# Another order for the first two groups of the first MLP, and W2 casts one by one between the squares

## The chip, the cores and the metric

The kernel runs on one core of one Trainium2 chip. The metric is device microseconds of one execution, the median of several runs.

## What is computed

The reference is a linear-attention recurrence with a decay per channel, followed by two MLPs over its output (batch 4, 8 heads, 768 tokens, head size 48; 3072 tokens of width 384; hidden width 2048):

```python
for t in range(S):                                   # per batch and head, state is D x D
    cur = einsum('bhd,bhe->bhde', u * k[t], v[t])
    y[t] = einsum('bhd,bhde->bhe', r[t], state + cur)
    state = w[..., None] * state + einsum('bhd,bhe->bhde', k[t], v[t])
x = y.transpose(0, 2, 1, 3).reshape(B * S, H * D)
h = x @ w_in;  g = h * tanh(softplus(h));  x = g @ w_out     # first MLP
h = maximum(x @ w_in2, 0);  out = h * h @ w_out2             # second MLP
```

## The kernel before, in words

**Tiles and steps.** The sequence is cut into 6 tiles of 128 steps; a tile holds 128 tokens of each of the 4 batches, 512 tokens in all. Per tile there are 16 *units*, one for each batch b and pair of heads p; `(j, u)` is unit u of tile j, and `u = 4 b + p`. A unit has a first half on TensorE (`unit_first`: two score matmuls, L1042, and the matmul of the state's increment, L1046) and a last half (`unit_last`: the matmul with the state, L1065, not in tile 0, and the two with the masked scores, L1070). VectorE works between them: `mask_scores` (L823) turns the scores into `at_sb`, without which the last half can't go on, and `update_state` (L835) adds the increment. When a batch's four units are through, VectorE adds the diagonal part (`take_y`, L806), TensorE transposes the result (`transposes`, L1016), ScalarE rounds it (`round_x`, L515) and VectorE takes the remainder (`rest_x`, L812). Before its first unit, a batch is loaded into one of two ring buffers; VectorE scales its r and k (`make_hats`, L787 and L788), GpSimd (`batch`, L426, L430, L432) forms the products r k u and scales k by token, VectorE sums the products (`diag_sum`, L796), and GpSimd (`batch_end`, L442) multiplies v by these sums.

**The MLPs.** Every float32 operand is split into a rounded part and a remainder, and each product is three matmuls of 128x512. Of the 16 slices f of 128 hidden channels, an `up_step` takes 9 matmuls (L1088 to L1090) into one of two banks, and a `down_step` 9 (L1101 six times, L1105 three times) into the accumulators. Slices go in groups of four. In the first MLP, ScalarE reads an up step's bank twice (`gate`: silu L544, tanh L545); after four gates it loads another function table (L570), does four arctangents (`arc`, L551) and four sines (`sin`, L557), loads the first table again (L575) and, when VectorE has multiplied (`gated`, L855), rounds (`round_g`, L525); VectorE takes the remainders (`rest_g`, L863). A gate of the next group overwrites what `rest_g` reads, so it waits for it. An up step waits until the bank's last reader is done (`h_used`, or `act_done` in the second MLP), a down step for `g_round` and `g_rest`.

**Weights.** Slices of W1 arrive by DMA in seven staging slots; ScalarE rounds slice f (`split_weights`, L500) and GpSimd, or VectorE for slices 0 and 1, takes the remainder (L402). SyncE reloads a slot (`reload_w1`) when its remainder is taken; its queue is in order, and load (1, 2) stands behind the reload of slice 11, which waits for the remainder of slice 4. Slices of W2 arrive in six slots; VectorE rounds them during the first MLP's last tile (`round_w2`, L781) and GpSimd takes the remainders. The second MLP's squares are ScalarE's relu (L584) and VectorE's product (`squared`, L872).

**Order.** Each engine runs a program written out by hand; semaphores tie them together. TensorE does tile j's MLP while it does the units of tiles j + 1 and j + 2: group i's down steps stand each between the halves of a unit, ahead of them are the up steps of group i + 1. The first two groups of tile 0 are written out apart (`first_up` and the rows around it on TensorE, `mlp1_group(0, 0, ...)` on ScalarE, `for u in range(1, AHEAD)` on VectorE). On VectorE tile 0's remaining groups run inside a loop on the chip, which begins with tile 0:

```python
def is_start(n):
    return isinstance(n, int) and n == 0
...
with dve.Fori(0, TILES - 2) as j:
    mlp1_tile(j)
```

TensorE, ScalarE and GpSimd have `mlp1_tile(0)` in front of a loop from 1.

## Time and profile before

| | us |
|---|---|
| median of 3 runs (lowest, highest) | 987.65 (986.63, 988.21) |
| the profiled execution | 988.16 |
| its span in the profile | 986.4 |
| TensorE busy | 961.7 (97%) |
| ScalarE busy | 490.9 (50%) |
| VectorE busy | 398.6 (40%) |
| GpSimd busy | 289.7 (29%) |

The span goes from the first to the last record of the profiled execution; its own time is 1.8 us longer. PE is TensorE, ACT ScalarE, DVE VectorE, POOL GpSimd, SPq the DMA queue of SyncE. A row's duration includes an instruction's way through its engine, so rows of one engine overlap; what a step costs in a stream is read from start to start.

### The profile page before, as it was taken

To read this page: it belongs to the slowest core of one execution; us is meant where nothing else is said; L and a number is where in the kernel's file an instruction comes from. 1 tells how busy PE (TensorE), PEld (TensorE's weight loads), DVE (VectorE), ACT (ScalarE), POOL (GpSimd) and SP (SyncE) were. 2 spreads that over 40 slices of the span, in tenths; PEclk is the share of its full clock that TensorE was granted. 3 is DMA by queue.
4 is the path that set the end of the run, shared out by engine and by line. 5 is a ranking of instruction groups with operands and counts; after the bars stand their busy time and mean duration, and the time that the engine had idled before them with its cause. 6 is when DMAs were issued, how large, how long until landed. Compare 5 with 4: busy or idle time off the path is not lost.

```text
span 986.4 us, 13325 instructions
## 1 busy us (share of the span) xinstructions
PE 961.7 (97%) x4642; PEld 791.0 (80%) x4642; DVE 398.6 (40%) x803; ACT 490.9 (50%) x847; POOL 289.7 (29%) x234
## 2 busy tenths in 40 slices
PE   5988999999999999999999989999999999999998
PEld 4877888888888888888887867888888888888887
DVE  5644655555555545555323742311312213113111
ACT  2336765755666676657578743323333233323322
POOL 4456611111212211111000544533333333333332
PEclk9997999999999999999999989999999999999999
DMA  7314111111211111111020220000000000000000
...
DMA packets 9539, 46.27 MB, mean 47 GB/s; under 512 B 1184, under 2 KB 1312, under 8 KB 6432
## 3 DMA queue, kind: packets, MB, share of 16 engines
...
q14 instruction: 15, 0.12, 0.0%
HBM read 41.09 MB, written 4.72 MB: 46 GB/s over the span
## 4 chain that ended last, share of the span: by engine, by line
PE 91%; DVE 2%; ACT 2%; POOL 2%; issue 1%; DMA 1%; DVEq 0%; POOLq 0%; ACTq 0%
PE acc L1101 25%; PE h L1088 13%; PE h L1089 13%; PE h L1090 13%; PE acc L1105 12%; PE y_ps L1070 4%; PE a_ps L1042 4%; PE a_ps L1046 3%; PE y_ps L1065 2%; PE y_ps L1016 1%; PE h L1046 1%; POOL w_sb L402 1%; DVE w_sb L781 1%; PE acc L1070 1%; DMA ring<-loads 1%
## 5 line engine op out<-in xcount | busy, mean ns | idle before, releaser
L1101 PE MATMUL acc<-g_sb,w_sb 128*128 128x512 f32 x1152 | 300.9, 396 | 0.0
L1101 PEld LDWEIGHTS acc<-g_sb,w_sb 128*128 128x128 f32 x1152 | 211.0, 188 | 41.7
L1088 PE MATMUL h<-x_sb,w_sb 128*128 (+1 forms) x576 | 231.9, 403 | 7.2 <-DVE hidden L872 4.8
L1089 PE MATMUL h<-x_sb,w_sb 128*128 (+1 forms) x576 | 227.4, 395 | 0.0
L1090 PE MATMUL h<-x_sb,w_sb 128*128 (+1 forms) x576 | 227.3, 395 | 0.0
L410 POOL TENSOR_TENSOR g_sb<-hidden,g_sb 128x512 fp32r<-128x512 f32 x96 | 123.4, 1287 | 248.0 <-ACT g_sb L525 248.0
L872 DVE SCALAR_TENSOR_TENSOR hidden<-h,hidden 128x512 f32<-128x512 f32 x96 | 66.3, 692 | 298.5 <-ACT hidden L584 282.2
L584 ACT ACTIVATE hidden<-h 128x512 f32<-128x512 f32 x96 | 57.4, 598 | 252.1 <-PE h L1090 252.1
L1105 PE MATMUL acc<-g_sb,w_sb 128*128 128x512 f32 x576 | 162.8, 390 | 0.4
L525 ACT ACTIVATE g_sb<-hidden 128x512 fp32r<-128x512 f32 x192 | 117.7, 626 | 82.8 <-PE acc L1105 53.4
L1088 PEld LDWEIGHTS h<-x_sb,w_sb 128*128 128x128 f32 x576 | 110.2, 191 | 29.8 <-issue 8.0
L1090 PEld LDWEIGHTS h<-x_sb,w_sb 128*128 128x128 f32 x576 | 110.0, 191 | 23.8
L1105 PEld LDWEIGHTS acc<-g_sb,w_sb 128*128 128x128 f32 x576 | 107.8, 188 | 24.8 <-POOL g_sb L410 1.8
L1089 PEld LDWEIGHTS h<-x_sb,w_sb 128*128 128x128 f32 x576 | 110.2, 191 | 21.6
L544 ACT ACTIVATE hidden<-h 128x512 f32<-128x512 f32 x96 | 57.5, 599 | 102.7 <-PE h L1090 87.9
L442 POOL TENSOR_TENSOR dv_sb<-ring,du_sb 128x384 f32<-128x384 f32 x22 | 24.4, 1110 | 274.3 <-DVE y_sb L806 268.6
L823 DVE TENSOR_TENSOR at_sb<-a_ps,mask 128x128 f32<-128x128 f32 x88 | 25.7, 292 | 147.7 <-PE a_ps L1046 124.9
L855 DVE SCALAR_TENSOR_TENSOR hidden<-hidden 128x512 f32<-128x512 f32 x96 | 59.9, 687 | 36.5 <-ACT hidden L557 36.0
L863 DVE TENSOR_TENSOR g_sb<-hidden,g_sb 128x512 fp32r<-128x512 f32 x96 | 70.6, 795 | 5.1 <-ACT g_sb L525 5.0
L402 POOL TENSOR_TENSOR w_sb<-ring,w_sb 128x768 fp32r<-128x768 f32 x16 | 31.5, 1990 | 102.6 <-DVE w_sb L781 102.6
L545 ACT ACTIVATE hidden<-h 128x512 f32<-128x512 f32 x96 | 57.0, 594 | 0.0
L1070 PE MATMUL y_ps<-ring,at_sb 128*128 128x48 f32 x336 | 50.8, 276 | 2.5 <-DVE at_sb L823 2.5
...
## 6 DMA issues: line engine op xcount, KB each, us to landing
...
x_sb<-loads SPq DMA_DIRECT2D x1, 1152.0 KB, 11.4
...
```

Source lines behind the costliest of these rows:

```text
L410: nc.gpsimd.tensor_tensor(g_sb[:, i, 1, :], c_sb[:, i, :], g_sb[:, i, 0, :].bitcast(F32), ALU.subtract).then_inc(g_rest, 1)
L525: nc.scalar.activation(g_sb[:, i, 0, :], c_sb[:, i, :], ACT.Copy).then_inc(g_round, 1)
L544: nc.scalar.activation(c_sb[:, i, :], h_ps[f % 2][:, :], ACT.Silu)
L855: nc.vector.scalar_tensor_tensor(out=c_sb[:, i, :], in0=t_sb[:, i, :], scalar=ROOT_HALF, in1=c_sb[:, i, :], op0=ALU.add, op1=ALU.mult).the ...
L863: nc.vector.tensor_tensor(g_sb[:, i, 1, :], c_sb[:, i, :], g_sb[:, i, 0, :].bitcast(F32), ALU.subtract).then_inc(g_rest, 1)
L872: nc.vector.scalar_tensor_tensor(out=c_sb[:, i, :], in0=h_ps[f % 2][:, :], scalar=0.0, in1=t_sb[:, i, :], op0=ALU.max, op1=ALU.mult).then_ ...
L1070: op = nc.tensor.matmul(y[:, h * HD:(h + 1) * HD], at_sb[:, u % 2, i, :], loaded(j, b)[:, VN0 + h * HD:VN0 + (h + 1) * HD], start=tile0, s ...
L1088: nc.tensor.matmul(h_ps[i][:, :], wt[0], xs[0], start=k == 0, stop=False)
L1089: nc.tensor.matmul(h_ps[i][:, :], wt[0], xs[1], start=False, stop=False)
L1090: op = nc.tensor.matmul(h_ps[i][:, :], wt[1], xs[0], start=False, stop=k == KT - 1)
L1101: nc.tensor.matmul(acc[c][:, :], w_sb[:, part, f, DM + c * P:DM + (c + 1) * P], g_sb[:, i, 0, :], start=f == 0 and part == 0, stop=False)
L1105: return nc.tensor.matmul(acc[c][:, :], w_sb[:, 0, f, DM + c * P:DM + (c + 1) * P], g_sb[:, i, 1, :], start=False, stop=f == FT - 1)
```

## The change

In the first two groups of tile 0:

- GpSimd takes the remainders of slices 2, 3 and 4 ahead of `batch_end(1, 0)` (before: 2 and 3 behind it), those of 5 and 6 behind `batch(1, 1)`, and 7 behind `batch_end(1, 1)` (before: 4 to 7 there).
- TensorE does up steps 4 and 5 one unit earlier each, sets down step 0 between the halves of unit (1, 7), shifts the remaining down steps by one unit, and does the last half of unit (1, 11) behind up step 8.
- ScalarE rounds products of group 0 between its sines and between the gates of group 1 (`first_groups`), and rounds W1 slices at other places.
- VectorE multiplies and takes remainders slice by slice between the masks and state updates of units (1, 6) and (1, 7), and does `diag_sum(1, 2)` last.

In the last tile of the first MLP, VectorE casts W2 slices 8 to 11 each behind a square, not all four ahead of them.

```diff
@@ -467,13 +467,14 @@
                 batch_end(0, b)
                 if b < BATCH - 1:
                     batch(*((0, 3), (1, 0))[b - 1])
+            for f in range(W1_DVE, 5):
+                split_weights(w1_stage, w1_in, f)
             batch_end(1, 0)
-            for f in range(W1_DVE, 4):
+            batch(1, 1)
+            for f in (5, 6):
                 split_weights(w1_stage, w1_in, f)
-            batch(1, 1)
             batch_end(1, 1)
-            for f in range(4, W1_EARLY - 1):
-                split_weights(w1_stage, w1_in, f)
+            split_weights(w1_stage, w1_in, 7)
             batch(1, 2)
             batch_end(1, 2)
             split_weights(w1_stage, w1_in, W1_EARLY - 1)
@@ -557,12 +558,12 @@
                 nc.scalar.activation(t_sb[:, i, :], t_sb[:, i, :], ACT.Sin, scale=2.0,
                                      bias=math.pi / 4).then_inc(sine, 1)
 
-            def mlp1_group(j, i, passed=None, when=1, slices=()):
+            def mlp1_group(j, i, passed=None, slices=()):
 
                 group = range(GROUP * i, GROUP * (i + 1))
                 for m, f in enumerate(group):
                     gate(j, f)
-                    if passed and m == when:
+                    if passed and m == 1:
                         round_x(*passed)
                     if m < len(slices):
                         for n in slices[m]:
@@ -575,6 +576,43 @@
                 nc.scalar.preload_act_table_set("silu_and_others")
                 for f in group:
                     round_g(j, f)
+
+            def first_groups():
+
+                for f in range(GROUP):
+                    gate(0, f)
+                    if f < GROUP - 1:
+                        split_weights(w1_stage, w1_in, 5 + f)
+                round_x(1, 0)
+                nc.scalar.preload_act_table_set("trig_and_small")
+                for f in range(GROUP):
+                    arc(0, f)
+                sin(0, 0)
+                sin(0, 1)
+                sin(0, 2)
+                round_g(0, 0)
+                sin(0, 3)
+                round_g(0, 1)
+                nc.scalar.preload_act_table_set("silu_and_others")
+                gate(0, 4)
+                round_g(0, 2)
+                gate(0, 5)
+                round_g(0, 3)
+                split_weights(w1_stage, w1_in, 8)
+                gate(0, 6)
+                round_x(1, 1)
+                split_weights(w1_stage, w1_in, 9)
+                gate(0, 7)
+                nc.scalar.preload_act_table_set("trig_and_small")
+                for f in range(GROUP, 2 * GROUP):
+                    arc(0, f)
+                for f in range(GROUP, 2 * GROUP):
+                    sin(0, f)
+                nc.scalar.preload_act_table_set("silu_and_others")
+                for f in range(GROUP, 2 * GROUP):
+                    round_g(0, f)
+                for f in range(10, 13):
+                    split_weights(w1_stage, w1_in, f)
 
             def relu_step(j, f, rounds=True):
                 t = FT * j + f
@@ -619,13 +657,12 @@
                     round_x(0, b - 1)
             round_x(0, BATCH - 1)
             act.sem_inc(acc_free, KT)
-            mlp1_group(0, 0, (1, 0), GROUP - 1, ((5,), (6,), (7,)))
-            split_weights(w1_stage, w1_in, 8)
+            first_groups()
 
             def mlp1_tile(j):
-                for i in range(GROUPS - 1):
-                    slices = (((9,), (10,), (11,), (12,)), ((13,), (14,), (15,)), ())[i] if is_start(j) else ()
-                    mlp1_group(j, i + 1, batch_at(j, i)[1], slices=slices)
+                for i in range(1 if is_start(j) else 0, GROUPS - 1):
+                    slices = ((13,), (14,), (15,)) if is_start(j) and i == 1 else ()
+                    mlp1_group(j, i + 1, batch_at(j, i)[1], slices)
                 if last_tile(j):
                     for f in range(GROUP):
                         relu_step(j + 1, f, f > 0)
@@ -911,22 +948,30 @@
             take_y(0, BATCH - 1)
             rest_x(0, BATCH - 1)
             dve.wait_ge(state, 2 * UNITS)
-            for u in range(1, AHEAD):
+            for u in range(1, 6):
                 mask_scores(1, u)
                 update_state(1, u - 1)
                 if u == PAIRS:
                     take_y(1, 0)
                     rest_x(1, 0)
-                if u != PAIRS + 1:
+                if u < PAIRS:
                     prepare_batch(1, u)
-                if u == AHEAD - 2:
-                    for f in range(GROUP):
-                        gated(0, f)
-            for f in range(GROUP):
-                rest_g(0, f)
-            update_state(1, AHEAD - 1)
+            gated(0, 0)
+            gated(0, 1)
+            mask_scores(1, 6)
+            update_state(1, 5)
+            rest_g(0, 0)
+            gated(0, 2)
+            mask_scores(1, 7)
+            rest_g(0, 1)
+            gated(0, 3)
+            update_state(1, 6)
+            rest_g(0, 2)
+            update_state(1, 7)
+            rest_g(0, 3)
             take_y(1, 1)
             make_hats(1, 2)
+            diag_sum(1, 2)
 
             def mlp1_tile(j):
                 for i in range(GROUPS):
@@ -951,14 +996,18 @@
                     for k in range(2 * i, min(2 * i + 2, KT)) if last_tile(j) else ():
                         round_x2(TILES, k, 0)
                         rest_x2(TILES, k, 0)
-                    if last_tile(j) and i:
+                    if last_tile(j) and tile is j and i:
                         for m in range(GROUP):
                             round_w2(GROUP * (i - 1) + m)
                     for f in range(GROUP * group, GROUP * (group + 1)):
                         if last_tile(j) and tile is not j:
                             squared(tile, f)
+                            round_w2(GROUP * (i - 1) + f)
                         else:
                             gated(tile, f)
+                    if is_start(j) and i == 0:
+                        for f in range(GROUP, 2 * GROUP):
+                            rest_g(j, f)
                     if now:
                         mask_scores(*units[3])
                         if keeps_state(*units[2]):
@@ -969,7 +1018,7 @@
                         if keeps_state(*units[3]):
                             update_state(*units[3])
                         take_y(*now)
-                    if not (last_tile(j) and tile is not j):
+                    if not (last_tile(j) and tile is not j) and not (is_start(j) and i == 0):
                         for f in range(GROUP * group, GROUP * (group + 1)):
                             rest_g(tile, f)
 
@@ -1149,13 +1198,14 @@
                 unit_first(1, f + 2)
             first_up(GROUP - 1)
             transposes(1, 0)
-            for u in (4, 5):
+            first_up(GROUP)
+            unit_last(1, 4)
+            unit_first(1, 5)
+            first_up(GROUP + 1)
+            for u in (5, 6):
                 unit_last(1, u)
                 unit_first(1, u + 1)
-            first_up(GROUP)
-            unit_last(1, 6)
-            unit_first(1, 7)
-            first_up(GROUP + 1)
+            down_step(0, 0)
             unit_last(1, 7)
 
             def mlp1_tile(j, last):
@@ -1178,8 +1228,17 @@
                         else:
                             pe.wait_ge(w_rest_pool, f - W1_DVE + 1)
                         up_step(MLP2 if tile is not j and last and m >= 2 else MLP1, tile, f)
+                        if is_start(j) and i == 1 and m == 0:
+                            unit_last(1, 3 * PAIRS - 1)
                         if passed and m == max(skip, 1):
                             transposes(*passed)
+                    if is_start(j) and i == 0:
+                        for m in range(1, GROUP):
+                            unit_first(1, 2 * PAIRS + m - 1)
+                            down_step(0, m)
+                            unit_last(1, 2 * PAIRS + m - 1)
+                        unit_first(1, 3 * PAIRS - 1)
+                        continue
                     for m in range(GROUP):
                         if now:
                             unit_first(now[0], PAIRS * now[1] + m)
```

What it makes of the order, in the listed programs. VectorE around units (1, 5) to (1, 7), before (L835 `update_state`, L806 `take_y`, L812 `rest_x`, L823 `mask_scores`, L796 `diag_sum(1, 2)`, L855 `gated`):

```order
L835 SCALAR_TENSOR_TENSOR st_sb<-st_sb,pw_sb,a_ps 48x48 x2
L806 TENSOR_TENSOR y_sb<-y_ps,dv_sb 128x384
L812 TENSOR_TENSOR x_sb<-y_ps,x_sb 128x3x128
L823 TENSOR_TENSOR at_sb<-a_ps,mask 128x128
L823 TENSOR_TENSOR at_sb<-b_ps,mask 128x128
L835 SCALAR_TENSOR_TENSOR st_sb<-st_sb,pw_sb,a_ps 48x48 x2
L823 TENSOR_TENSOR at_sb<-a_ps,mask 128x128
L823 TENSOR_TENSOR at_sb<-b_ps,mask 128x128
L835 SCALAR_TENSOR_TENSOR st_sb<-st_sb,pw_sb,a_ps 48x48 x2
L796 TENSOR_REDUCE du_sb<-dq_sb 128x8
L855 SCALAR_TENSOR_TENSOR hidden<-hidden 128x512 x4
L823 TENSOR_TENSOR at_sb<-a_ps,mask 128x128
```

And now, from the mask of unit (1, 5) on (L860 `mask_scores`, L872 `update_state`, L892 `gated`, L900 `rest_g`):

```order
L860 TENSOR_TENSOR at_sb<-a_ps,mask 128x128
L860 TENSOR_TENSOR at_sb<-b_ps,mask 128x128
L872 SCALAR_TENSOR_TENSOR st_sb<-st_sb,pw_sb,a_ps 48x48 x2
L892 SCALAR_TENSOR_TENSOR hidden<-hidden 128x512 x2
L860 TENSOR_TENSOR at_sb<-a_ps,mask 128x128
L860 TENSOR_TENSOR at_sb<-b_ps,mask 128x128
L872 SCALAR_TENSOR_TENSOR st_sb<-st_sb,pw_sb,a_ps 48x48 x2
L900 TENSOR_TENSOR g_sb<-hidden,g_sb 128x512
L892 SCALAR_TENSOR_TENSOR hidden<-hidden 128x512
L860 TENSOR_TENSOR at_sb<-a_ps,mask 128x128
L860 TENSOR_TENSOR at_sb<-b_ps,mask 128x128
L900 TENSOR_TENSOR g_sb<-hidden,g_sb 128x512
```

`diag_sum` no longer stands ahead of the four products; two products now stand ahead of the mask of unit (1, 6), and the rest are spread.

GpSimd from `batch_end(0, 3)` on, before (L442 `batch_end`, L402 a remainder of W1, L426 to L432 `batch`):

```order
L442 TENSOR_TENSOR dv_sb<-x_sb,du_sb 128x384
L442 TENSOR_TENSOR dv_sb<-ring,du_sb 128x384
L402 TENSOR_TENSOR w_sb<-x_sb,w_sb 128x768 x2
L426 TENSOR_TENSOR dq_sb<-ring 128x384
L430 TENSOR_TENSOR ring<-ring,pt_sb 128x512
L432 TENSOR_TENSOR dq_sb<-dq_sb,u_sb 128x384
L442 TENSOR_TENSOR dv_sb<-ring,du_sb 128x384
L402 TENSOR_TENSOR w_sb<-x_sb,w_sb 128x768 x4
```

And now:

```order
L442 TENSOR_TENSOR dv_sb<-x_sb,du_sb 128x384
L402 TENSOR_TENSOR w_sb<-x_sb,w_sb 128x768 x3
L442 TENSOR_TENSOR dv_sb<-ring,du_sb 128x384
L426 TENSOR_TENSOR dq_sb<-ring 128x384
L430 TENSOR_TENSOR ring<-ring,pt_sb 128x512
L432 TENSOR_TENSOR dq_sb<-dq_sb,u_sb 128x384
L402 TENSOR_TENSOR w_sb<-x_sb,w_sb 128x768 x2
L442 TENSOR_TENSOR dv_sb<-ring,du_sb 128x384
L402 TENSOR_TENSOR w_sb<-x_sb,w_sb 128x768
```

Three remainders have moved ahead of `batch_end(1, 0)`, and two ahead of `batch_end(1, 1)`.

VectorE at the end of the first MLP's last tile, before (L781 cast of W2, L872 `squared`):

```order
L855 SCALAR_TENSOR_TENSOR hidden<-hidden 128x512 x4
L863 TENSOR_TENSOR g_sb<-hidden,g_sb 128x512 x4
L781 CAST w_sb<-ring 128x768 x4
L872 SCALAR_TENSOR_TENSOR hidden<-h0,hidden 128x512
L872 SCALAR_TENSOR_TENSOR hidden<-h1,hidden 128x512
L872 SCALAR_TENSOR_TENSOR hidden<-h0,hidden 128x512
L872 SCALAR_TENSOR_TENSOR hidden<-h1,hidden 128x512
L872 SCALAR_TENSOR_TENSOR hidden<-h0,hidden 128x512
```

And now (L818 cast, L909 `squared`):

```order
L892 SCALAR_TENSOR_TENSOR hidden<-hidden 128x512 x4
L900 TENSOR_TENSOR g_sb<-hidden,g_sb 128x512 x4
L909 SCALAR_TENSOR_TENSOR hidden<-h0,hidden 128x512
L818 CAST w_sb<-ring 128x768
L909 SCALAR_TENSOR_TENSOR hidden<-h1,hidden 128x512
L818 CAST w_sb<-ring 128x768
L909 SCALAR_TENSOR_TENSOR hidden<-h0,hidden 128x512
L818 CAST w_sb<-ring 128x768
L909 SCALAR_TENSOR_TENSOR hidden<-h1,hidden 128x512
L818 CAST w_sb<-ring 128x768
```

Each square but the first has one cast ahead of it. The order of `rest_g` for slices 4 to 7 on VectorE is the same in both programs: behind `take_y(1, 2)`.

## Rows read from the trace of the kernel before

**Rows 1.** Who waited for whom, TensorE, 140 us to the end: total, times, longest.

```profile
PE h L1088 <- DVE hidden L872: 4.8, 1, 4.8
PE h L1088 <- ACT hidden L545: 0.6, 1, 0.6
```

**Rows 2.** Timeline of TensorE, first groups: start, duration, line, shapes, [idle before, releaser].

```profile
69.93 0.49 PE L1016 MATMUL y_ps<-ident,y_sb 128*128 128x128 f32 x3
72.24 0.46 PE L1065 MATMUL y_ps<-st_sb,ring 112*128 112x96 f32 x2 [1.82 <-DVE x_sb L812]
...
84.10 0.36 PE L1065 MATMUL y_ps<-st_sb,ring 112*128 112x96 f32 x2
...
88.01 0.77 PE L1088 MATMUL h<-x_sb,w_sb 128*128 128x512 f32 x1 [1.82 <-ACT hidden L545]
...
95.24 0.37 PE L1042 MATMUL a_ps<-ring 48*128 48x128 f32 x1
```

**Rows 3.** Busy time by window, all engines; granted TensorE clock is third from the end.

```profile
88.01:93.83 5.82, 5.82 (x16) 4.60 (x17) 3.54 (x7) 2.53 (x5) 4.02 (x3) 0.52 0.43 177
109.24:118.05 8.81, 8.81 (x43) 7.00 (x42) 5.21 (x9) 6.11 (x11) 4.42 (x5) 1.00 0.36 136
```

**Rows 4.** Timeline of the DMA queue: issue of load (1, 2).

```profile
72.81 0.38 SPq L303 DMA_DIRECT2D ring<-loads  x1
```

**Rows 5.** Timeline of GpSimd, 70 to 80 us.

```profile
70.50 7.13 POOL L402 TENSOR_TENSOR w_sb<-x_sb,w_sb 128x768 fp32r<-128x768 f32 x4
78.67 1.00 POOL L426 TENSOR_TENSOR dq_sb<-ring 128x384 f32<-128x384 f32 x1 [1.04 <-DMA ring<-loads]
```

**Rows 6.** Timeline of VectorE, 82 to 90 us.

```profile
82.02 0.55 DVE L796 TENSOR_REDUCE du_sb<-dq_sb 128x8 f32<-128x384 f32 x1 [3.59 <-POOL dq_sb L432]
82.48 2.49 DVE L855 SCALAR_TENSOR_TENSOR hidden<-hidden 128x512 f32<-128x512 f32 x4
...
85.41 0.55 DVE L835 SCALAR_TENSOR_TENSOR st_sb<-st_sb,pw_sb,a_ps 48x48 f32<-48x48 f32 x2
...
89.11 0.56 DVE L806 TENSOR_TENSOR y_sb<-y_ps,dv_sb 128x384 f32<-128x384 f32 x1
```

**Rows 7.** Timeline of ScalarE, 75 to 86 us.

```profile
75.00 2.17 ACT L557 ACTIVATE hidden<-hidden 128x512 f32<-128x512 f32 x4
...
83.20 2.44 ACT L525 ACTIVATE g_sb<-hidden 128x512 fp32r<-128x512 f32 x4 [4.72 <-DVE hidden L855]
```

**Rows 8.** Timeline of TensorE, last tile of the first MLP.

```profile
578.50 0.39 PE L1090 MATMUL h<-x_sb,w_sb 128*128 128x512 f32 x1
583.67 0.77 PE L1088 MATMUL h<-x_sb,w_sb 128*128 128x512 f32 x1 [4.78 <-DVE hidden L872]
...
590.15 1.52 PE L1101 MATMUL acc<-g_sb,w_sb 128*128 128x512 f32 x6
```

**Rows 9.** Timeline of VectorE, last tile of the first MLP.

```profile
577.76 5.17 DVE L781 CAST w_sb<-ring 128x768 fp32r<-128x768 f32 x4
582.85 1.28 DVE L872 SCALAR_TENSOR_TENSOR hidden<-h,hidden 128x512 f32<-128x512 f32 x2
```

**Rows 10.** Timeline of GpSimd, 43 to 60 us.

```profile
43.26 0.83 POOL L442 TENSOR_TENSOR dv_sb<-x_sb,du_sb 128x384 f32<-128x384 f32 x1 [0.75 <-DVE y_sb L806]
...
57.82 1.61 POOL L430 TENSOR_TENSOR ring<-ring,pt_sb 128x512 f32<-128x512 f32 x1
```

**Rows 11.** Timeline of VectorE, 44 to 60 us.

```profile
44.31 0.68 DVE L787 TENSOR_TENSOR ring<-ring,pw_sb 128x512 f32<-128x512 f32 x1
...
46.69 0.29 DVE L823 TENSOR_TENSOR at_sb<-a_ps,mask 128x128 f32<-128x128 f32 x1 [0.27 <-PE h L1046]
...
56.79 1.50 DVE L787 TENSOR_TENSOR ring<-ring,pw_sb 128x512 f32<-128x512 f32 x1
58.21 1.77 DVE L788 TENSOR_TENSOR ring<-ring,pi_sb 128x512 f32<-128x512 f32 x1
```

**Rows 12.** Timeline of TensorE: last half of unit (0, 14).

```profile
48.56 0.98 PE L1070 MATMUL acc<-x_sb,at_sb 128*128 128x48 f32 x4
```

## The prediction

> **What bounds the kernel now.** I read first who waits for whom on TensorE. From 140 us to the end it waits only twice, 4.8 us for a square on VectorE and 0.6 us for a gate [rows 1]. So TensorE's stream is the path that sets the end, nearly everywhere without a hole, and a microsecond that it loses in tile 0 arrives at the end whole. The places to look at are its holes and the stretches at its low clock.
>
> Then its timeline [rows 2]. At 72.24 it has waited 1.82 us for `rest_x` of batch (1, 0). The last half of unit (1, 6) begins at 84.10; from there to up step 6 at 88.01 only one more last half runs, since the mask of (1, 7) and then gates 4 and 5 are late. Behind each hole the clock is down: from 88.01 to 93.83 the granted clock is 0.52, about 1.2 GHz, while from 109.24 to 118.05 it is 1.00, that is 2.4 GHz [rows 3].
>
> Why the gates are late is read backward over four engines. ScalarE had finished the sines at 77.2 and waits 4.72 us, to 83.20, for the products [rows 7]. VectorE has them to do from 82.48, and sat idle before 82.02 for GpSimd, because `diag_sum(1, 2)` stands ahead of them [rows 6]. GpSimd began batch (1, 2) at 78.67, when its load had landed [rows 5]. That load was issued at 72.81 [rows 4]: the queue held it until GpSimd had taken the remainder of slice 4, and the four remainders 4 to 7 only began at 70.50 [rows 5].
>
> The other wait: up step 1 of tile 6's group is done just after 578.50, and the next up step starts at 583.67, released by a square [rows 8]. VectorE made four casts, 5.17 us from 577.76, ahead of that square [rows 9].
>
> **Part 1, the first two groups: the loss removed.** From the transposes at 69.93 to unit (1, 12) at 118.05 there are 48.1 us [rows 2, 3]. The work in it at the high clock: four up steps and one set of transposes take 8.81 us [rows 3], so 2.12 for an up step with 0.35 for the transposes; a down step has as many matmuls. Between 95.24 and 109.24 four down steps with both halves of a unit each take 14.0 us [rows 2, 3], so the two halves of a unit take 1.4. Added up: 14.0, 8.8, four more up steps 8.5, two more sets of transposes 0.7, three pairs of halves 4.2, a last half 0.45: 36.6 us. Lost in this stretch are 11.5 us, of which the two holes are 5.5 and the low clock the rest. All of it goes: up step 4 now fills the first hole; slice 4 is done 25 us earlier, so the load of batch (1, 2) waits only for the units of (1, 0); and the products stand ahead of `diag_sum`.
>
> **What is late next** are three waits; slice 12's unit is the common end.
> - Mask (1, 6) now stands behind products 0 and 1. The first sine is done at about 75.6 and each takes 0.54 [rows 7], a product 0.63 [rows 6]; so they end at 76.9, or 77.7 if GpSimd's last operation of batch (1, 2) is in the way. TensorE has the scores at 77.3 and the mask takes 0.5; then the state update, 0.55, holds the next scores [rows 6]. Wait 0.5 to 1.2; I take 0.9.
> - `take_y(1, 1)` has on VectorE three updates, four remainders, two products, a mask and itself ahead of the transposes, about 6.5 us from the end of mask (1, 6); TensorE has 6.1 us of work meanwhile. Wait 0 to 0.9; I take 0.5.
> - The last half of unit (1, 11) now runs behind up step 8. `rest_g` of slice 4 still stands behind `take_y(1, 2)`, which waits for that last half: the condition that would put it ahead is true only for a plain integer, and on VectorE tile 0's number is a loop register. From that last half, TensorE has 2.45 us (up step 9, transposes) to up step 10, which needs gate 8: update 0.55, `take_y` 0.56, remainder 0.63, gate 1.1 [rows 6, 7] and four hand-overs, 3.1 in all. So 0.7 us, and up to 1.8 more if GpSimd is in a remainder of slices 10 to 12, 1.78 each [rows 5]. I take 1.2.
>
> With 0.2 for refilling TensorE, 2.8 us of new waits (bounds 1.2 and 4.8). Part 1 gives 8.7.
>
> **Part 1, a new cost earlier.** GpSimd was idle from 44.1, after `batch_end(0, 3)` [rows 10]; now it takes slices 2, 3 and 4 there, 1.78 each. VectorE starts `make_hats(1, 0)` at 44.31, 0.68 an operation [rows 11]. What such operations do beside GpSimd's is seen at 58.21: 1.77 instead of 0.68, ended 0.55 after GpSimd's operation did (59.43) [rows 10, 11]. So an operation of two SBUF inputs waits for GpSimd's to end. Laid out for 44.31: first hat 45.9 to 46.5, second 48.2 to 48.9, then `rest_x` and mask (0, 14), which ended at 47.18 before [rows 11] and now ends at 49.85. TensorE took it at 48.56 [rows 12]: 1.3 us late, and 0.1 more for mask (0, 15). The whole program behind shifts by 1.4. If instead both only slowed each other as the pair at 56.79 did, 3.3 us for both [rows 11], the hats would be over at 47.6 and nothing would wait. Bounds 0 and 1.6; I take 1.4, since the ends of the single rows fit it.
>
> The Trainium skill says the same of the mechanism, and it speaks against this change: by its page SBUF — State Buffer, section "SBUF: two separate sides", VectorE and GpSimd hold one pair of ports for a whole instruction, and the other blocks fully. The rows at 58.21 and 57.82 agree, with 1.77 us. By that rule the sum below holds; by plain slowing it would be 1.4 us less.
>
> **Part 2, the casts.** Square 0 starts at 577.76 instead of the casts [rows 9] and takes 0.69, so it is done at 578.45, ahead of TensorE's 578.73. Square 1 needs its relu, not the casts, and has 2 us of room. From 578.73 to 590.15 are 11.4 us [rows 8] for two up steps, 4.2: the wait of 4.8 and the low clock behind it (2.3) go, 7.2 us. What moves back: casts 10 and 11 now wait for squares 2 and 3, and those for relus behind down steps 12 and 13; the last remainder on GpSimd then ends some 9 us after TensorE leaves the up steps, and the first remainder of a product of the second MLP is queued behind it, 1.5 us before TensorE needs it. I cost that at nothing; without the cover it is the excess over 1.5.
>
> **Sum.** 8.7 - 1.4 + 7.2 = 14.5 us. The profiled execution took 988.16 us, so 973.7; the median of the runs is 0.5 lower: **973.2 us**. A measurement of this kernel can tell about 0.2%, 2 us, from no change.
>
> **The rivals.**
> - *The clock falls once more.* Between up step 5 and down step 0 only halves of units run now, 3.6 us with the wait in it. Against the high clock there: behind the holes at 70 and at 84, each with halves of units around it, it was lost [rows 2, 3]. For it: TensorE is at work for three quarters of that time. A fall cost 2.3 us in part 2's stretch and some 3.0 in each of the two others (the 6 us of low clock above). Time 975.5 to 976.2. Chance 0.25.
> - *Fewer new waits.* The hats slip between GpSimd's operations (the 3.3 us of the pair [rows 11]) and the waits come out at their lower bounds: 970.2 to 971.8. Chance 0.12.
> - *One part doesn't do what it says.* Either GpSimd is late for the second MLP and TensorE waits at the first down step instead of the third up step, 980.4; or up steps 6 and 7 still wait as long as now for another engine, 981.9. For it: GpSimd is at 29% only in the mean. Against: the 1.5 us of room, and 9 us for slice 8, which GpSimd has done by 90.6 while TensorE asks for it at 99.9. Chance 0.06.
> - *Slower.* TensorE falls to the low clock at about 76 us and the three short waits, one in every third step, never let it back before group 2. It doubles 32 us of work and hides the 2.8 us of waits: 29 us more, 1002 us. It decides from where 14.5 us of work are doubled, a low clock held for 29 us. Against: behind each hole of the trace it was back within 8 us, once up steps ran. Chance 0.02.
>
> **How the numbers follow.** The forecast has 0.55. Its own range: waits 1.2 to 4.8 and the hats 0 to 1.6 give 970.2 to 975.4. With the clock's fall added the range is 970.4 to 976.8, which leaves out one part failing, the slower case and the tails. Faster by over 0.2% is every case but the last: 0.96; within 0.2%: 0.02, an unseen wait of 14 us; slower 0.02.
>
> **What would show it.** Right: no hole over 1.5 us on TensorE between 69 and 120 us; unit (1, 12) at 110.8 instead of 118.05; mask (0, 14) ended near 49.9 and up step 0 about 1.4 us later than now; a wait of about 1 us before up step 10, released through `rest_g`; no wait of TensorE near 580 and its clock at 1.00 there. Wrong: hats of batch (1, 0) in under 3 us; granted clock under 0.9 in any window between 74 and 112; a wait of a down step for GpSimd's remainder at the start of the second MLP; any new wait behind 120 us.

## The result, and the profile after

The changed kernel takes **975.73 us** (median of 4 runs, 974.48 to 976.18) against 987.93 (986.63 to 989.09) before: ratio 0.9884, 95% interval 0.9859 to 0.991. That is 12.2 us less, where 14.5 were forecast; the time lies in the range, 2.5 us above the predicted 973.2. The profiled execution is 976.18 us, its span 974.5.

| place | before | after | gained | forecast |
|---|---|---|---|---|
| unit (1, 12) begins | 117.98 | 113.33 | 4.65 | 7.3 |
| from there to the first down step of the second MLP | 472.17 | 464.85 | 7.3 | 7.2 |
| from there to the end of the span | 396.25 | 396.3 | 0 | 0 |

Unit (1, 12) is read at its first matmul in TensorE's timeline, which starts at 117.98 in the trace of before; the 118.05 of the prediction is the same place in another view. The end of the second row is at 590.15 before [rows 8] and at 578.18 now, from which the rest follows. So part 2 gave what it should, and the whole miss lies ahead of 113 us.

TensorE's waits from 40 us to the end of the changed kernel (total, times, longest):

```profile
PE h L1137 <- ACT hidden L546: 2.6, 2, 2.1
PE acc L1119 <- DVE at_sb L860: 0.8, 1, 0.8
...
PE y_ps L1119 <- DVE at_sb L860: 0.4, 1, 0.4
```

The 4.8 us for a square [rows 1] are gone. In place of the holes of 1.82 us [rows 2] there are 0.8 and 0.4 us for masks, and one of 2.1 us for a gate. They stand in TensorE's timeline of the changed kernel, together with what is read against rows 2 (start, duration, line, shapes, idle before and releaser):

```profile
49.54 1.09 PE L1119 MATMUL acc<-x_sb,at_sb 128*128 128x48 f32 x4 [0.77 <-DVE at_sb L860]
...
70.59 0.49 PE L1065 MATMUL y_ps<-ident,y_sb 128*128 128x128 f32 x3
...
77.90 0.39 PE L1114 MATMUL y_ps<-st_sb,ring 112*128 112x96 f32 x2
78.65 0.65 PE L1119 MATMUL y_ps<-ring,at_sb 128*128 128x48 f32 x4 [0.36 <-DVE at_sb L860]
79.22 0.37 PE L1091 MATMUL a_ps<-ring 48*128 48x128 f32 x1
...
79.86 2.70 PE L1150 MATMUL acc<-g_sb,w_sb 128*128 128x512 f32 x6
...
83.59 0.36 PE L1114 MATMUL y_ps<-st_sb,ring 112*128 112x96 f32 x2
...
104.90 0.49 PE L1065 MATMUL y_ps<-ident,y_sb 128*128 128x128 f32 x3
107.47 0.77 PE L1137 MATMUL h<-x_sb,w_sb 128*128 128x512 f32 x1 [2.08 <-ACT hidden L546]
...
111.17 0.39 PE L1137 MATMUL h<-x_sb,w_sb 128*128 128x512 f32 x1
...
113.33 0.37 PE L1091 MATMUL a_ps<-ring 48*128 48x128 f32 x1
```

From 70.59 to 113.33 are 42.7 us, against 48.1 before from the same transposes. The prediction counts 36.6 us of work there, so 6.1 are lost, not 2.8. Two durations between starts carry half of that: down step 0, from 79.86 to 83.59, takes 3.73 us, and up step 10, from 107.47 to the first matmul of up step 11 at 111.17, takes 3.70; at the high clock a step of nine matmuls takes 2.12. The windows of the changed kernel (busy time of PE, PEld, DVE, ACT, POOL with counts; granted clock third from the end) say why:

```profile
76.00:80.00 4.00, 3.64 (x28) 2.99 (x28) 3.13 (x8) 3.98 (x7) 0.35 (x1) 1.00 0.01 2
80.00:84.00 4.00, 4.00 (x15) 3.17 (x14) 3.20 (x8) 3.99 (x8) 0.00 (x0) 0.57 0.02 4
84.00:88.00 4.00, 4.00 (x22) 3.23 (x22) 3.44 (x7) 1.48 (x5) 0.00 (x0) 1.00 0.64 230
104.00:108.00 4.00, 1.92 (x9) 1.44 (x8) 4.00 (x3) 1.76 (x3) 4.00 (x3) 0.93 0.83 295
108.00:112.00 4.00, 4.00 (x13) 3.17 (x12) 3.49 (x4) 2.88 (x7) 3.92 (x3) 0.65 0.01 4
112.00:116.00 4.00, 4.00 (x22) 3.02 (x21) 0.49 (x2) 3.73 (x6) 4.00 (x4) 1.00 0.00 0
```

The granted clock is 0.57 where down step 0 runs and 0.65 where up step 10 does, so much of both windows is at 1.2 GHz; beside them it is 1.00. Below, this is called a fall of the clock. Each of these steps is 1.6 us too long, and the next one is at the high clock again.

VectorE, GpSimd and ScalarE of the changed kernel at the two places that the prediction speaks of, first VectorE's timeline:

```profile
44.31 2.09 DVE L824 TENSOR_TENSOR ring<-ring,pw_sb 128x512 f32<-128x512 f32 x1
46.33 2.29 DVE L825 TENSOR_TENSOR ring<-ring,pi_sb 128x512 f32<-128x512 f32 x1
...
49.01 0.28 DVE L860 TENSOR_TENSOR at_sb<-a_ps,mask 128x128 f32<-128x128 f32 x1
...
102.96 0.56 DVE L872 SCALAR_TENSOR_TENSOR st_sb<-st_sb,pw_sb,a_ps 48x48 f32<-48x48 f32 x2 [0.96 <-PE y_ps L1119]
...
104.02 7.00 DVE L900 TENSOR_TENSOR g_sb<-hidden,g_sb 128x512 fp32r<-128x512 f32 x4
```

The first of these four alone, in a narrower window:

```profile
104.02 2.13 DVE L900 TENSOR_TENSOR g_sb<-hidden,g_sb 128x512 fp32r<-128x512 f32 x1
```

GpSimd's:

```profile
44.05 6.25 POOL L402 TENSOR_TENSOR w_sb<-x_sb,w_sb 128x768 fp32r<-128x768 f32 x3
...
101.96 5.86 POOL L402 TENSOR_TENSOR w_sb<-x_sb,w_sb 128x768 fp32r<-128x768 f32 x3 [6.21 <-ACT w_sb L501]
```

ScalarE's:

```profile
106.24 0.60 ACT L545 ACTIVATE hidden<-h 128x512 f32<-128x512 f32 x1 [2.96 <-DVE g_sb L900]
```

At 44 us the hats of batch (1, 0) take 2.09 and 2.29 us instead of 0.68 each [rows 11], under GpSimd's three remainders. At 104 us the four remainders of slices 4 to 7 take 7.00 us, where four operations of this size took 2.5 [rows 6]: they take turns with GpSimd's slices 11 and 12 and with its `batch_end` and `batch` behind them. GpSimd's slice 11 had begun at 103.77, just ahead of the first remainder, which takes 2.13 us. Gate 8 waits 2.96 us for that one, and up step 10 for gate 8.

The last tile of the first MLP, VectorE:

```profile
573.13 0.68 DVE L909 SCALAR_TENSOR_TENSOR hidden<-h,hidden 128x512 f32<-128x512 f32 x1
573.73 0.55 DVE L818 CAST w_sb<-ring 128x768 fp32r<-128x768 f32 x1
574.93 0.69 DVE L909 SCALAR_TENSOR_TENSOR hidden<-h,hidden 128x512 f32<-128x512 f32 x1 [0.65 <-ACT hidden L622]
```

TensorE, the first down step of the second MLP, and the three matmuls with GpSimd's first remainder:

```profile
578.18 1.52 PE L1150 MATMUL acc<-g_sb,w_sb 128*128 128x512 f32 x6
...
589.74 0.84 PE L1154 MATMUL acc<-g_sb,w_sb 128*128 128x512 f32 x3
```

GpSimd, the first remainder of the second MLP:

```profile
587.13 1.29 POOL L410 TENSOR_TENSOR g_sb<-hidden,g_sb 128x512 fp32r<-128x512 f32 x1
```

A cast of 0.55 us now stands between two squares; TensorE waits for none, and its clock is 1.00 there. GpSimd's first remainder is done at 588.4, and TensorE comes to it 1.3 us later.

### The profile page after: what moved, and what is told of

The parts are those of the page before. It is cut to its first block, busy times and chain, and to the rows that moved or that the text cites. A ratio compares the mean times of both kernels' runs of the same rounds, so it can differ in the third digit from the quotient of the medians.

```text
span 974.5 us, 13325 instructions
## 1 busy us (share of the span) xinstructions
PE 956.3 (98%) x4642; PEld 786.9 (81%) x4642; DVE 399.3 (41%) x803; ACT 490.4 (50%) x847; POOL 289.3 (30%) x234
## 4 chain that ended last, share of the span: by engine, by line
PE 94%; POOL 2%; DVE 2%; ACT 1%; issue 1%; DMA 0%; DVEq 0%; POOLq 0%; ACTq 0%
PE acc L1150 26%; PE h L1137 13%; PE h L1139 13%; PE h L1138 13%; PE acc L1154 13%; PE y_ps L1119 4%; PE a_ps L1091 4%; PE a_ps L1095 3%; PE y_ps L1114 2%; PE y_ps L1065 1%; POOL w_sb L402 1%; PE h L1095 1%; PE acc L1119 1%; POOL g_sb L410 1%; DVE g_sb L900 0%
## 5 line engine op out<-in xcount | busy, mean ns | idle before, releaser
L909 DVE SCALAR_TENSOR_TENSOR hidden<-h,hidden 128x512 f32<-128x512 f32 x96 | 66.4, 692 | 293.4 <-ACT hidden L622 280.0
L1137 PEld LDWEIGHTS h<-x_sb,w_sb 128*128 128x128 f32 x576 | 109.1, 189 | 24.6 <-issue 3.2
L1139 PEld LDWEIGHTS h<-x_sb,w_sb 128*128 128x128 f32 x576 | 108.8, 189 | 23.3
L1138 PEld LDWEIGHTS h<-x_sb,w_sb 128*128 128x128 f32 x576 | 109.2, 190 | 21.3
L442 POOL TENSOR_TENSOR dv_sb<-ring,du_sb 128x384 f32<-128x384 f32 x22 | 24.2, 1102 | 261.0 <-DVE y_sb L843 243.6
L860 DVE TENSOR_TENSOR at_sb<-a_ps,mask 128x128 f32<-128x128 f32 x88 | 25.6, 291 | 145.8 <-PE a_ps L1095 123.0
L900 DVE TENSOR_TENSOR g_sb<-hidden,g_sb 128x512 fp32r<-128x512 f32 x96 | 74.7, 836 | 5.1 <-ACT g_sb L526 5.0
L892 DVE SCALAR_TENSOR_TENSOR hidden<-hidden 128x512 f32<-128x512 f32 x96 | 60.1, 686 | 37.3 <-ACT hidden L558 36.8
L402 POOL TENSOR_TENSOR w_sb<-ring,w_sb 128x768 fp32r<-128x768 f32 x16 | 30.9, 1944 | 102.7 <-DVE w_sb L818 102.7
L552 ACT ACTIVATE hidden<-hidden 128x512 f32<-128x512 f32 x96 | 52.6, 619 | 0.3
```

Of the source, the lines that this page charges most:

```text
L892: nc.vector.scalar_tensor_tensor(out=c_sb[:, i, :], in0=t_sb[:, i, :], scalar=ROOT_HALF, in1=c_sb[:, i, :], op0=ALU.add, op1=ALU.mult).the ...
L900: nc.vector.tensor_tensor(g_sb[:, i, 1, :], c_sb[:, i, :], g_sb[:, i, 0, :].bitcast(F32), ALU.subtract).then_inc(g_rest, 1)
L909: nc.vector.scalar_tensor_tensor(out=c_sb[:, i, :], in0=h_ps[f % 2][:, :], scalar=0.0, in1=t_sb[:, i, :], op0=ALU.max, op1=ALU.mult).then_ ...
L1137: nc.tensor.matmul(h_ps[i][:, :], wt[0], xs[0], start=k == 0, stop=False)
L1138: nc.tensor.matmul(h_ps[i][:, :], wt[0], xs[1], start=False, stop=False)
L1139: op = nc.tensor.matmul(h_ps[i][:, :], wt[1], xs[0], start=False, stop=k == KT - 1)
```

## The experiments

Each time is the median of its runs; the difference goes by the kernel before in the same session (986.71 us for e1 to e4, 986.87 for e5 to e8, 987.25 for e9 to e12). Each experiment is the changed kernel with the lines shown, but e2 and e6, which start from the kernel before. Intervals that overlap tell no difference between two runs. The last column is one trace each.

| run | median | to before | ratio, 95% interval | unit (1, 12) |
|---|---|---|---|---|
| e1 | 981.38 | -5.3 | 0.993 to 0.9957 | 112.35 |
| e2 | 979.71 | -7.0 | 0.9914 to 0.9941 | 116.73 |
| e3 | 972.17 | -14.5 | 0.9839 to 0.987 | 109.09 |
| e4 | 973.62 | -13.1 | 0.9848 to 0.9878 | 110.19 |
| e5 | 974.14 | -12.7 | 0.9851 to 0.9882 | 110.89 |
| e6 | 985.98 | -0.9 | 0.9974 to 0.9992 | 116.97 |
| e7 | 971.56 | -15.3 | 0.9823 to 0.985 | 108.94 |
| e8 | 970.86 | -16.0 | 0.9817 to 0.9844 | 108.34 |
| e9 | 974.69 | -12.6 | 0.9862 to 0.9891 | 111.98 |
| e10 | 975.09 | -12.2 | 0.9864 to 0.9893 | 112.11 |
| e11 | 979.21 | -8.0 | 0.9902 to 0.9927 | 116.54 |
| e12 | 970.62 | -16.6 | 0.9817 to 0.9842 | 108.10 |

### e1 and e2: each part alone

e1 has the first groups changed and the casts as before, e2 (below) the casts alone.

```diff
-                    if last_tile(j) and i:
+                    if last_tile(j) and tile is j and i:
                         for m in range(GROUP):
                             round_w2(GROUP * (i - 1) + m)
...
                             squared(tile, f)
+                            round_w2(GROUP * (i - 1) + f)
```

> The change without its second part: the four casts of W2 slices 8 to 11 stand ahead of the squares again. Theory (the parts add up): the hole of 4.8 us near 573 us and the low clock behind it are back, so 7.2 us slower than the changed kernel, about 983.0 us; unit (1, 12) begins at 113.3 us as in the changed kernel. Rival (the casts' gain is partly an effect of the first part, since GpSimd and the queue stand differently): more than 1 us away from 983.0.

> The kernel before with the second part alone: each cast of W2 slices 8 to 11 behind a square. Theory: 7.2 us faster than before, about 980.7 us, unit (1, 12) at 118.05 us as before, no wait of TensorE for a square. Rival: GpSimd comes late for the second MLP's first down steps, and less than 6 us are gained.

Measured: -5.3 and -7.0, together -12.3, the whole change. In e1 the wait of 4.8 us for a square is back, in e2 it is gone. From unit (1, 12) to the end of the span are 868.4 us in the kernel before, and 861.2 in e2 as in the changed kernel. So the miss is not in part 2 nor in how the parts meet. But e1's 981.38 is 1.6 us under the 983.0 expected, more than the 1 us that its expectation allows. Its trace shows 1.0 of that: the clock did not fall at 80 us (1.00, where the changed kernel's trace has 0.57), so unit (1, 12) begins at 112.35 and not at 113.33. The rest is open. In e2 unit (1, 12) begins 1.25 us earlier than before with the same program up to there, so executions differ by that much.

### e3: VectorE's tile 0 apart from its loop

```diff
-            with dve.Fori(0, TILES - 2) as j:
+            mlp1_tile(0)
+            with dve.Fori(1, TILES - 2) as j:
                 mlp1_tile(j)
```

> The changed kernel with VectorE's tile 0 written ahead of its loop, so that the remainders of products 4 to 7 really stand ahead of the mask of unit (1, 11). Theory: the wait of 2.1 us before up step 10 goes, since gate 8 no longer waits for them; in its place the last half of unit (1, 11) waits about 1.1 us for its mask, which now comes after them (100.45 + 2.5 + 0.5 against 102.35 us). If the clock falls only behind the longer hole, 2.7 us faster than the changed kernel, 973.0 us; if it falls all the same, 1.1 us faster, 974.6 us. Rival (the wait before up step 10 has another cause, such as slice 10's remainder on GpSimd): that hole stays, and the time is 975.7 us or more.

Now tile 0's number is a plain integer on VectorE, the branch that the change added is taken, and `rest_g` of slices 4 to 7 stands ahead of the masks. The hole before up step 10 is gone. A smaller wait took its place, at the last half of unit (1, 11), in TensorE's timeline of this kernel:

```profile
101.91 0.65 PE L1120 MATMUL y_ps<-ring,at_sb 128*128 128x48 f32 x4 [0.89 <-DVE at_sb L860]
```

The mask of that unit is now behind four remainders. The clock is 1.00 from 60 us on, and unit (1, 12) begins 4.2 us earlier than in the changed kernel's trace, 0.4 of it already at the transposes of batch (1, 0) (70.17, 70.59): a hole of 2.1 and two falls are gone, waits of 0.9 and 0.3 are new. So there is no such hole once the branch is taken.

### e4: GpSimd waits ahead of slice 11

```diff
                         for f in range(W1_EARLY + 4 * i, min(W1_EARLY + 4 * i + 4, FT)):
+                            if f == 11:
+                                pool.wait_ge(g_rest, GROUP + 1)
                             split_weights(w1_stage, w1_in, f)
```

> The changed kernel, where GpSimd takes the remainder of W1 slice 11 only after VectorE's remainder of product 4. Theory (of the 2.1 us before up step 10, 0.7 are the chain of hand-overs and 1.4 are VectorE's operation blocked by GpSimd's on slice 11): VectorE's remainder takes 0.7 us instead of about 1.5, the hole shrinks to 0.6 to 0.8 us, and with it the clock stays at 1.00 between 108 and 111 us: 3.0 us faster than the changed kernel, 972.7 us. If the clock falls even behind a hole of 0.7 us: 974.3 us. Rival (the two engines only slow each other, or the chain alone makes the hole): hole of 2 us as before, 975.7 us.

VectorE's order is that of the changed kernel; only GpSimd stands back until the first `rest_g` of the group is done. GpSimd's timeline of this kernel:

```profile
101.85 1.84 POOL L402 TENSOR_TENSOR w_sb<-x_sb,w_sb 128x768 fp32r<-128x768 f32 x1 [6.21 <-ACT w_sb L503]
104.67 4.47 POOL L402 TENSOR_TENSOR w_sb<-x_sb,w_sb 128x768 fp32r<-128x768 f32 x2 [0.98 <-DVE g_sb L902]
```

TensorE's, up step 10:

```profile
105.92 0.47 PE L1139 MATMUL h<-x_sb,w_sb 128*128 128x512 f32 x1 [0.64 <-ACT hidden L548]
```

The first remainder takes 0.68 us here instead of 2.13. The hole went from 2.08 to 0.64 us and the clock stayed at 1.00. So of its 2.1 us, 1.4 were GpSimd's operation on slice 11 ahead of that one remainder, and 0.7 the chain that the prediction laid out. Both are shown apart: e3 takes away the order, e4 the neighbour. The time, 973.62, is 0.9 above the 972.7 expected. In this trace the transposes of batch (1, 0), ahead of anything that the edit touches, start at 71.56, 1.0 us later than in the changed kernel's.

### e5: the hats ahead of the early remainders

```diff
+            pool.wait_ge(hats, PAIRS + BATCH)
             for f in range(W1_DVE, 5):
                 split_weights(w1_stage, w1_in, f)
```

> The changed kernel, where GpSimd takes the remainders of W1 slices 2 to 4 only after VectorE has made the hats of batch (1, 0), instead of at once. Theory (VectorE's two-input operations are blocked by GpSimd's): the two hats take 1.3 us instead of 4.4, the wait of 0.8 us at unit (0, 14) goes, up step 0 begins at 55.4 instead of 56.5 us. Because the clock came back at about 59.3 us in either kernel, only 0.7 us of it should reach the transposes at 70.6 us: 0.7 to 1.1 us faster than the changed kernel. Rival (slices 5 to 7 come later for it, or the hats' delay was absorbed): the same time as the changed kernel within 0.3 us.

The hats take 0.68 us each again, nothing waits at unit (0, 14), and the transposes of batch (1, 0) start at 69.18 instead of 70.59, 1.4 us earlier. The hole before up step 10 stays, with the clock at 0.70 and 0.87 in the windows from 104 and 108. To the median, each to its own before, this gave 0.1 to 0.5 us, within the intervals: the medians can't tell that gain. Nor are the 1.4 us all the hats': with the early remainders and the change's order those transposes start between 70.17 and 71.56 us in eight traces (mean 70.8), with the hats first at 69.18, 69.51 and 70.29 (e5, e8, e12; mean 69.7). That is 1.1 us between the means. The expectation took 0.7 from one pair of traces.

### e6: GpSimd's order alone

The kernel before, with only the change's lines on GpSimd. The forecast's reading was that slice 4 being late held load (1, 2), and with it the second hole.

> The kernel before with GpSimd's order of the change alone; TensorE, ScalarE and VectorE as before. Theory (the second hole of the kernel before comes from the load that waits for slice 4): load (1, 2) is issued at about 68 instead of 72.8 us, the sum of batch (1, 2) is done by 78 us, and the hole between unit (1, 6) and up step 6 with the low clock behind it goes, 6.1 us, less 0.7 for the hats: 5.4 us faster than before. The hole before unit (1, 4) and its low clock stay. Rival (the products wait for diag_sum in any case, so the order on VectorE and ScalarE is what gains): less than 2 us faster than before.

It gained 0.9 us at the median (983.61 to 987.81 over 11 runs; the profiled one is the slowest). The reading of the second hole is right: load (1, 2) goes out at 67.98 instead of 72.81 [rows 4], and unit (1, 8) begins at 90.5 instead of 95.24. But the profile shows most of the 4.7 us given back: unit (1, 12) begins at 116.97, 1.0 us earlier than before. GpSimd, at 95 us of this kernel:

```profile
95.22 8.59 POOL L402 TENSOR_TENSOR w_sb<-x_sb,w_sb 128x768 fp32r<-128x768 f32 x4
```

VectorE:

```profile
95.98 1.64 DVE L788 TENSOR_TENSOR ring<-ring,pw_sb 128x512 f32<-128x512 f32 x1
97.54 2.32 DVE L789 TENSOR_TENSOR ring<-ring,pi_sb 128x512 f32<-128x512 f32 x1
...
100.88 4.68 DVE L856 SCALAR_TENSOR_TENSOR hidden<-hidden 128x512 f32<-128x512 f32 x4
105.60 0.29 DVE L824 TENSOR_TENSOR at_sb<-a_ps,mask 128x128 f32<-128x128 f32 x1
```

TensorE:

```profile
106.14 0.65 PE L1071 MATMUL y_ps<-ring,at_sb 128*128 128x48 f32 x4 [1.96 <-DVE at_sb L824]
```

Four slices of W1 run without a pause on GpSimd from 95.22 to 103.8; in the kernel before they ran from 96.45 to 104.1. The hats of batch (1, 3) take 1.64 and 2.32 us beside them, much as before (1.75 and 2.31). New is where the four products stand: before, they began at 105.69, behind GpSimd's slices, and took 2.50 us; here they begin at 100.88, beside the last two, and take 4.68. The mask of unit (1, 11) comes at 105.60, and TensorE waits 1.96 us, with the clock at 0.95 and 0.62 in the two windows from 104 us. VectorE's stream had moved 4.8 us earlier and GpSimd's slices only 1.2. The low gain was foreseen by the rival, its cause by nobody: the hole had kept the products apart from GpSimd's slices.

### e7 and e8: two remainders early, and the hats first

On top of e3: the mask of unit (1, 11), then `rest_g` 4 and 5, and 6 and 7 behind `take_y` as before. e8 has e5's wait as well.

```diff
                         mask_scores(*units[3])
+                        if is_start(j) and i == 0:
+                            rest_g(j, GROUP)
+                            rest_g(j, GROUP + 1)
```

> The kernel of e3 (VectorE's tile 0 ahead of its loop), but the mask of unit (1, 11) first, then the remainders of products 4 and 5, and those of 6 and 7 at the end as in the changed kernel. Theory: neither the last half of unit (1, 11) nor up step 10 waits for more than 0.3 us, about 0.9 us faster than e3. Rival (ScalarE's roundings of slices 10 to 12 or slice 10's remainder on GpSimd are next in line): a hole of about 1 us before up step 10, same time as e3.

> e7 and e5 in one kernel. Theory (they are independent): 0.7 to 1.1 us faster than e7, the fastest of all. Rival: the wait only moves from unit (0, 14) to a later one, and it is as fast as e7.

-15.3 and -16.0 us. The intervals of e3, e7 and e8 overlap, so the runs don't tell the order of these three. In e7 the wait at unit (1, 11) is gone too and the clock is 1.00 from 60 us on. In e8 the clock fell once, to 0.87 and 0.70 in the windows from 76 and 80: down step 0 takes 3.72 us. So neither hats nor remainders decide on that fall.

### e9: the changed kernel again

> The changed kernel once more, for its clock. Theory (whether the clock falls in the 3.6 us between up step 5 and down step 0 differs from execution to execution; it did in one of the four profiles with this order there, those of the changed kernel, e1, e3 and e4): a time of 974.5 us where the kernel before has 986.8, and a profile with the clock at 1.00 or near 0.6 from 80 to 84 us, either of them. Rival (it falls always in this kernel, and the other orders behind it matter): near 0.6 again. Behind the hole of 2.1 us before up step 10 it falls in either case.

974.69 us, -12.6. Its windows:

```profile
80.00:84.00 4.00, 4.00 (x15) 3.20 (x13) 3.28 (x8) 3.99 (x8) 0.00 (x0) 0.58 0.02 4
...
104.00:108.00 4.00, 1.92 (x10) 1.41 (x10) 4.00 (x3) 1.68 (x3) 4.00 (x3) 1.00 0.81 295
108.00:112.00 4.00, 4.00 (x20) 2.80 (x18) 3.58 (x4) 3.60 (x8) 3.92 (x3) 1.00 0.02 4
```

At 80 us the clock fell as in the first trace; at 108, behind the same hole of 2.1 us, it did not (1.00, against 0.65), and unit (1, 12) begins 1.35 us earlier. One program, two outcomes: a fall behind such a hole is not certain, and the expectation that it comes in either case failed.

**What a fall costs at the end of its stretch** is read between traces that differ in it alone. From the transposes of batch (1, 0) to those of batch (1, 1) are 14.67 us in e1, e3, e4, e5 and e7 (14.66 to 14.67), where the clock stayed, and 15.74 to 15.75 in the changed kernel, e8 and e9, where it fell. So the fall at 80 us costs 1.1 us there, not 1.6: the slow step hides the wait of 0.33 for `take_y(1, 1)`. From the transposes of batch (1, 1) to unit (1, 12) are 26.99 us in the changed kernel and 25.57 in e9: the fall behind the hole costs 1.4.

**All executions.** Each has its mean granted clock on record. It is 0.996 where the trace shows both falls (the changed kernel), 0.998 where it shows one (e5, e8, e9, e10) and 1.000 where none (e3, e4, e7, e12). This program ran eight times, four here and four for the result. Three read 0.996 (976.18, 976.18, 976.08 us), two 0.998 (975.29, 974.83) and three 1.000 (974.48, 974.27, 974.54). Read like this, it falls twice, once or not at all, and without a fall it takes about 974.4 us. The 1.7 us between the two ends are less than the 2.5 of the traces; why is open.

### e10, e11 and e12: what stands in the gap at 77 us

e10 puts four matmuls of 128x512 into the wait ahead of the last half of unit (1, 6). They write an accumulator whose contents down step 0 then overwrites, so the result keeps its value. e12 is e8 with the same lines. e11 makes that gap longer instead.

```diff
             for u in (5, 6):
+                if u == 6:
+                    for _ in range(4):
+                        nc.tensor.matmul(acc[0][:, :], w_sb[:, 0, 0, 0:P], x_sb[:, 0:1, 0, 0, :],
+                                         start=True, stop=True)
                 unit_last(1, u)
```

e11 instead:

```diff
             for u in (5, 6):
+                if u == 6:
+                    pe.wait_ge(g_rest, 1)
                 unit_last(1, u)
```

> The changed kernel with four matmuls of 128x512 into an accumulator that is not yet in use, 0.9 us of work, ahead of the last half of unit (1, 6), where TensorE waits 0.4 to 0.8 us for the mask. Their result is overwritten by down step 0. Theory (the stretch without wide matmuls is what lets the clock fall at 80 us): clock at 1.00 from 76 to 88 us, and the median 0 to 0.5 us better than e9, since the fall is spared where it would come and at most 0.3 us of the added work is outside the wait. Rival (the fall there has nothing to do with what TensorE does in that stretch): near 0.6 in some profiles as before, and 0.2 us slower than e9.

> The changed kernel, where the last half of unit (1, 6) also waits for the remainder of product 0, so that the hole there grows by 1.2 us and TensorE is without a wide matmul for 4.8 us instead of 3.6. Theory (a longer stretch without wide matmuls makes the fall sure): clock down to about 0.5 in the windows from 78 to 84 us, and 1.2 us for the wait and 1 to 1.6 us for the clock slower than e9, less what take_y(1, 1) waits less: 1.5 to 2.8 us. Rival (no more likely than before): 1.2 us slower or less, clock at 1.00.

> e8, the fastest so far, with the four wide matmuls of e10. Its profile had the clock at 0.87 and 0.70 from 76 to 84 us. Theory: clock at 1.00 throughout, and 0 to 1 us faster than e8's 970.9 us, the fastest of all. Rival: 0.5 us slower than e8, as the wait to be filled is only 0.4 us there.

The windows of e10:

```profile
76.00:80.00 4.00, 4.00 (x31) 3.39 (x30) 3.36 (x8) 3.98 (x7) 0.32 (x1) 1.00 0.00 2
80.00:84.00 4.00, 4.00 (x23) 3.40 (x23) 3.78 (x11) 3.84 (x8) 0.00 (x0) 1.00 0.12 23
...
108.00:112.00 4.00, 4.00 (x14) 3.05 (x12) 2.25 (x3) 3.25 (x6) 3.92 (x4) 0.71 0.00 0
```

The clock stays at 1.00 where down step 0 runs. From the transposes of batch (1, 0) to down step 0 are 9.59 us here and 9.61 in e12, against 9.26 to 9.28 in the eight traces without the wide matmuls: they cost 0.3 us there. To the transposes of batch (1, 1) it is 14.68, as in e1 without a fall: the wait for `take_y(1, 1)` is gone for it. Behind the hole at 107 us it fell as before. The time is that of e9 (975.09, 974.69), so the median shows nothing of the 0 to 0.5 us expected. All four executions of e10 have the mean clock of one fall (0.998), and two of e9's four that of none.

e11's hole, in TensorE's timeline:

```profile
80.11 0.46 PE L1114 MATMUL y_ps<-st_sb,ring 112*128 112x96 f32 x2 [1.77 <-DVE g_sb L900]
```

and its windows:

```profile
80.00:84.00 4.00, 3.89 (x16) 3.29 (x17) 1.95 (x6) 2.17 (x5) 0.00 (x0) 0.56 0.02 4
84.00:88.00 4.00, 4.00 (x16) 3.33 (x15) 1.88 (x6) 2.23 (x4) 0.00 (x0) 0.59 0.00 0
```

The hole grew from 0.36 to 1.77 us, and the low clock from one window to two. Up step 6 begins at 87.40 instead of e9's 84.25, 3.15 us later: 1.4 us more waiting, the rest the halves of units around down step 0 at the low clock as well (first matmul of unit (1, 6)'s last half to down step 0: 2.27 us). The kernel is 4.5 us slower than e9, where 1.5 to 2.8 were expected; the other 1.4 are the fall behind up step 10's hole (0.90 and 0.67 in the windows from 108 and 112), which e9 happened not to have.

e12 has no fall from 60 us on, only the 0.6 us for a gate as a wait of TensorE, and the lowest median, 970.62 us: 4.1 us (0.4%) under e9 and 16.6 under the kernel before. To e8 (970.86) and e7 no difference can be told.

**The clock at 77 to 84 us, all traces.** Eight traces have the changed order there with nothing put in (the changed kernel, e1, e3, e4, e5, e7, e8, e9): it fell in three. In the two with wide matmuls it stayed; in the one with a longer hole it fell. **Behind a hole of about 2 us before up step 10** it fell in five of six (not in e9), and behind e6's 1.96; behind holes of 0.6 and 0.9 (e4, e3) not. That small matmuls and a wait let it fall, and that filling prevents it, is borne out by two traces without a fall where three of eight had one, and by e12, where all five executions read 1.000 and two of e8's five 0.998. That is support, not proof.

## Why the prediction was right or wrong

- **Path, and part 2: right.** TensorE's stream sets the end; 4.8 us of wait and 2.3 of low clock went, 7.3 measured, and e2 alone gave 7.0. The 1.5 us of room for GpSimd's first remainder was 1.3.
- **The loss in the stretch, 11.5 us: right.** The work of 36.6 us and the losses seen after (0.85 for the wait at unit (1, 6), 2.2 for up step 10, two falls of 1.6) add to 42.9 against 42.7 measured. In e7, without a fall or a hole before up step 10, the stretch takes 37.8 us: 36.6 and the waits at unit (1, 6) and for `take_y(1, 1)`. That slice 4 is done 25 us earlier is a slip, as it is 22 (50.3 against 72.3); nothing hangs on it.
- **Wait at mask (1, 6): right**, 0.85 for a forecast of 0.9. It splits over unit (1, 6): 77.90 to 79.22 takes 1.32, 0.36 of it shown as idle.
- **Wait for `take_y(1, 1)`: over by 0.5** in the changed kernel, where the slow down step 0 hides it; 0.33 in e1, e3, e4, e5 and e7, where the clock did not fall.
- **Wait before up step 10: mechanism right, size off.** 2.2 us for 1.2 taken, inside its bounds (0.7 to 2.5). The step took the chain and 0.5 of the 1.8 us that it allowed for GpSimd; 1.4 came, since three of GpSimd's remainders ran back to back from 101.96 and VectorE had to let one end (e4). That the branch is never taken on VectorE was read correctly, and e3 confirms it.
- **Hats of batch (1, 0): mechanism right, size off.** 2.09 and 2.29 us, mask (0, 14) ends at 49.5 instead of the 49.85 laid out, up step 0 starts 1.1 us later (forecast 1.4). At the transposes of batch (1, 0) only 0.66 of it is left in this pair of traces (70.59 against 69.93). The matmuls of up step 0 start 0.43 us apart at first, as at 1.2 GHz, and 0.23 apart once the clock is back; from up step 0 to up step 1 are 5.36 us in the trace of before and 4.95 in the changed kernel's, since the later start met fewer of them at the low clock. (The granted clock reads 1.00 for both from 55.4 to 59.4 us; only the spacing tells it.) This differs from execution to execution: in e2, with the program of before up to there, it is 4.47, and the transposes are at 69.06. Over all traces the hats cost 1.1 to 1.3 us (mean 70.8 with early remainders, 69.7 with the hats first, 69.5 in before and e2), so 1.4 was nearly right. The Trainium skill's page SBUF — State Buffer, section "SBUF: two separate sides", has an operation of VectorE with two inputs in SBUF and one of GpSimd that reads SBUF lock each other out for a whole instruction. The trace agrees, with 2.09 against e5's 0.68 for the same operation.
- **The clock: the step that failed.** The forecast counted none and gave a fall to a rival, at 975.5 to 976.2 us. The rival's time is what was measured, and its place, between up step 5 and down step 0, is right. But it foresaw one fall of 2.3 to 3.0 us; in the trace there were two, which cost 1.1 and 1.4 at the end of their stretches, the second behind the hole at 107 us. So its time came out partly by luck. The sum put nothing for the clock behind the wait before up step 10, though it held that wait possible up to 2.5 us: the hole of 2.1 costs itself and, in five of six traces here, a fall. Of the 2.5 us by which the median is above 973.2, some 1.3 are the clock's (975.73 against 974.4 in the executions without a fall) and 1.2 the rest.
- **Sum.** 14.5 forecast, 11.9 between the spans of the two traces. The two falls cost 2.5. The waits cost 0.8 more than counted: 1.0 more before up step 10, 0.2 less for `take_y(1, 1)` by the traces without a fall. The hats cost 0.7 less in this pair, and part 2 gave 0.1 more. Together 12.0. The 0.7 comes from when the clock came back in up step 0, which scatters by more, so that part is luck.
- **The rivals.** Fewer waits, one part failing, and slower did not come; the last because the clock was back within 4 us each time.
